# Eight ScalarE activations per diagonal replaced by one GpSimd multiplication

**Profile.** One profiled execution on the slowest core, in us unless ns is written; L12 is line 12 of the kernel. 1 busy time (PEld: TensorE's weight loads), 2 busy tenths in 40 slices (PEclk: granted clock), 3 DMA queues, 4 the chain that ended last, 5 costly groups with the idle time before them and its releaser, 6 DMA issues.

```text
span 777.7 us, 12430 instructions
## 1 busy us (share of the span) xinstructions
PE 717.4 (92%) x4936; PEld 465.1 (60%) x4936; DVE 390.2 (50%) x787; ACT 319.1 (41%) x788; POOL 145.9 (19%) x179
## 2 busy tenths in 40 slices
PE   4789879999999899999999899998999899998998
PEld 4667656556665566556665566555665566555654
DVE  6686747445574476451855383643836431453200
ACT  2303524545245513564135623466234543365240
POOL 5640441002410151001601051100611010000000
PEclk9899989999999999998999999999999999999999
DMA  9990051000250007000070006100000000000000
GB/s 256 350 274 32 5 148 57 1 1 1 74 167 2 1 22 219 0 1 1 22 219 0 1 2 198 41 2 2 11 21 1 0 12 21 1 1 1 20 11 30
DMA packets 36921, 43.36 MB, mean 56 GB/s; under 512 B 2560, under 2 KB 27264, under 8 KB 36608
## 3 DMA queue, kind: packets, MB, share of 16 engines
q1 hardware_dynamic: 36864, 42.57, 17.9%
HBM read 37.84 MB, written 4.72 MB: 55 GB/s over the span
## 4 chain that ended last, share of the span: by engine, by line
PE 81%; ACT 6%; DVE 5%; issue 4%; POOL 1%; DMA 1%; SPq 1%; ACTq 0%; DVEq 0%; POOLq 0%
PE bank L759 71%; PE bank L763 5%; PE bank L922 3%; PE bank L918 2%; ACT shared L418 2%; DVE nmax L564 1%; ACT L501 1%; DMA k_sb<-in_kT 1%; DVE shared L577 1%; ACT shared L407 1%; ACT k_sb L397 1%; ACT act_sb L392 1%; DVE dec L528 1%; DVE idec L539 1%; DVE idec L537 1%
## 5 line engine op out<-in xcount | busy, mean ns | idle before, releaser
L759 PE MATMUL bank<-xk_sb,wk_sb 128*128 128x384 f32 x384 | 138.5, 500 | 4.1 <-ACT act_sb L392 4.1
L759 PE MATMUL bank<-wv_sb,k_sb 128*128 128x384 f32 x384 | 141.2, 502 | 0.0
L564 DVE TENSOR_REDUCE nmax<-bank 128x1 f32<-128x128 f32 (+5 forms) x96 | 55.5, 619 | 115.9 <-PE bank L759 115.9
L759 PEld LDWEIGHTS bank<-xk_sb,wk_sb 128*128 128x128 f32 x384 | 68.4, 189 | 50.8 <-ACT act_sb L392 8.4
L759 PEld LDWEIGHTS bank<-wv_sb,k_sb 128*128 128x128 f32 x384 | 68.0, 191 | 39.2 <-issue 4.6
L407 ACT ACTIVATE shared<-bank,nmax 128x128 f32<-128x128 f32 (+5 forms) x96 | 59.9, 629 | 51.2 <-DVE nmax L564 50.9
L346 POOL TENSOR_TENSOR state<-state,carry 112x512 f32<-112x512 f32 x20 | 21.0, 1048 | 284.0 <-DVE state L609 158.5
L759 PE MATMUL bank<-xT_sb,wqk_sb 128*128 128x384 f32 x192 | 63.3, 487 | 0.2 <-ACT xT_sb L445 0.2
L763 PE MATMUL bank<-ident,shared 128*128 128x128 f32 x336 | 49.3, 279 | 14.7 <-ACT shared L418 9.0
L392 ACT ACTIVATE act_sb<-bank 128x384 f32<-128x384 f32 x64 | 31.4, 490 | 76.4 <-PE bank L759 76.4
L445 ACT COPY xT_sb<-bank 128x384 f32<-128x384 f32 x24 | 11.5, 478 | 124.4 <-PE bank L922 124.4
(11 more groups left out here) (87 smaller groups left out, 1047.4 us busy)
## 6 DMA issues: line engine op xcount, KB each, us to landing
rk_sb<-in_rk SPq DMA_DIRECT2D x24, 384.0 KB, 6.5
v_sb<-in_v SPq DMA_DIRECT2D x24, 256.0 KB, 6.9
w_sb<-in_wT SPq DMA_DIRECT2D x24, 227.5 KB, 4.3
r_sb<-in_rT SPq DMA_DIRECT2D x24, 224.0 KB, 4.5
k_sb<-in_kT SPq DMA_DIRECT2D x24, 224.0 KB, 5.7
out<-out_sb SPq DMA_DIRECT2D x24, 192.0 KB, 1.9
wk_sb<-in_w_k SPq DMA_DIRECT2D x1, 1536.0 KB, 10.8
wv_sb<-in_w_v SPq DMA_DIRECT2D x1, 1536.0 KB, 14.4
```

Source lines behind the costliest of these rows:

```text
L564: d.tensor_reduce(nmax[:, n:n + 1], scores(h, i, e)[:, 0:w], axis=AX.X, op=ALU.max, negate=True).then_inc(max_ready, 1)
L759: return nc.tensor.matmul(out, lhsT, rhs, start=start, stop=stop)
```

**Timings so far.**

| what | value |
|---|---|
| time, median of 3 | 779.38 us (777.35 to 779.46) |
| the profiled execution: time, span | 779.46 us, 777.7 us |
| mean granted TensorE clock | 0.984 |
| TensorE busy | 717.4 us (92%) |
| VectorE busy | 390.2 us (50%) |
| ScalarE busy | 319.1 us (41%) |
| GpSimd busy | 145.9 us (19%) |
| chain that ended last | PE 81%, ACT 6%, DVE 5%, issue 4%, POOL 1% |

**Reference program.**

```python
def _attn_ref(r, k, v, w, u):          # (4, 8, 768, 48)
    for t in range(S):
        cur = np.einsum('bhd,bhe->bhde', u[None] * k[:, :, t], v[:, :, t])
        y[:, :, t] = np.einsum('bhd,bhde->bhe', r[:, :, t], state + cur)
        state = w[:, :, t][..., None] * state + np.einsum('bhd,bhe->bhde', k[:, :, t], v[:, :, t])
    ...
# y, as (4, 768, 384), goes through:
# _moe_ref: 4 experts of causal attention (64 wide), the best 2 of 4 per token, gated and summed
# _moe2_ref: mixes each token with the one before, relu(xk @ w_k)**2 @ w_v, times sigmoid(xr @ w_r)
```

**Patch.**

`diagonal(n)` moves from ScalarE's program to GpSimd's. Instead of eight activations (identity times one head's bonus as scale), one multiplication of 128 x 1024 elements: the identity repeated over the heads, times the bonus repeated over the columns. Its waits are the same two. On GpSimd, diagonals 0 and 1 stand after the products and decays of chunk 1, later ones between the carries and products, and two of each half behind the decays of its last chunk.

```diff
--- before.py
+++ after.py
@@ -335,6 +335,16 @@
                 g.tensor_tensor(k_sb[:, :, lo:mid], k_sb[:, :, lo:mid], back[:, :, 0:HALF][:, :, ::-1], ALU.mult)
                 g.tensor_tensor(k_sb[:, :, mid:hi], k_sb[:, :, mid:hi], ion[:, :, 1:SEG], ALU.mult).then_inc(hats_ready, 1)
 
+            def diagonal(n):
+
+                pool.wait_ge(bonus_ready, n + 1)
+                if n >= 2:
+                    pool.wait_ge(y_psum, n - 1)
+                g.tensor_tensor(att[:, n % 2, :, :, :].rearrange("p h c x -> p c h x"),
+                                bc(ident[:, :].unsqueeze(1).unsqueeze(1), [P, PAIRS, 2, P]),
+                                bc(bonus[:, n % NC, :].rearrange("p (c h) -> p c h", h=2).unsqueeze(3), [P, PAIRS, 2, P]),
+                                ALU.mult).then_inc(diag_ready, 1)
+
             def carried(n):
 
                 c = n % NC
@@ -348,15 +358,21 @@
             for n in range(2):
                 products(n)
                 decayed(n)
+            pool.wait_ge(const_ready, 1)
+            diagonal(0)
+            diagonal(1)
             products(2)
             carried(0)
             decayed(2)
+            diagonal(2)
             carried(1)
             products(3)
             decayed(3)
             carried(2)
             products(4)
             decayed(4)
+            diagonal(3)
+            diagonal(4)
             products(5)
             decayed(5)
             for h in range(NHF - 1):
@@ -365,6 +381,7 @@
                 if has(h + 2):
                     products(n0 + 3)
                     decayed(n0 + 3)
+                diagonal(n0 + 2)
                 carried(n0 + 1)
                 if has(h + 2):
                     products(n0 + 4)
@@ -374,6 +391,8 @@
 
                     products(n0 + 5)
                     decayed(n0 + 5)
+                    diagonal(n0 + 3)
+                    diagonal(n0 + 4)
 
         @block.scalar
         def _(act):
@@ -417,29 +436,14 @@
                             act.wait_ge(oT_psum, h * STEPS + m)
                         a.copy(probT[:, j * P:(j + nj) * P], bank[:, 4 + K % 2, 0:nj * P]).then_inc(pt_ready, 1)
 
-            def diagonal(n):
-
-                act.wait_ge(bonus_ready, n + 1)
-                if n >= 2:
-                    act.wait_ge(y_psum, n - 1)
-                for x in range(H):
-                    i = a.activation(att[:, n % 2, x % 2, x // 2, :], ident[:, :], ACT.Copy, scale=bonus[:, n % NC, x:x + 1])
-                i.then_inc(diag_ready, 1)
-
             def linear_step(h, s):
                 n = HC * h + s
-                if s == 0:
-                    diagonal(n)
-                elif s == 2:
-                    diagonal(n)
                 if s < HC and n % NC < NC - 1:
                     U = updates_until(n)
                     act.wait_ge(ktok_psum, U + 1)
                     if U >= 2:
                         act.wait_ge(upd_psum, U - 1)
                     a.copy(ktok[:, U % 2, :, :].rearrange("p a r -> p (a r)"), bank[:, 4, 0:PAIRS * R]).then_inc(ktok_ready, 1)
-                if s == 0:
-                    diagonal(n + 1)
                 if s >= 1:
                     act.wait_ge(y_psum, n)
                     a.copy(xT_sb[:, :, (s - 1) * P:s * P], bank[:, 6, 0:F].rearrange("p (t x) -> p t x", t=KT)).then_inc(xT_ready, 1)
@@ -473,7 +477,6 @@
                         act.wait_ge(out_ready, h * HC)
                     a.activation(sg_sb[:, t, :], bank[:, r_bank(h, t), 0:F], ACT.Sigmoid).then_inc(r_ready, 1)
 
-            act.wait_ge(const_ready, 1)
             for s in range(L_STEPS):
                 linear_step(0, s)
             queries(0, 0)
```

**Effect.** The edit cost 2.6% of the run time.

The kernel took 799.24 us (797.15 to 800.88) after the change, against 779.42 us (777.35 to 780.23) for the kernel before measured beside it: a ratio of 1.0262, with a 95% interval of 1.0241 to 1.0282. It is slower, some 20 us, where 784.4 us was forecast in a range of 781 to 789.

The account below looks back on a forecast made before the run. TensorE was taken as the limit over most of the span, busy 92%. The sum was 779.4 + 4.0 (start) + 1.5 (gates) - 0.5 (first linear stage) = 784.4 us, 8 times in 10 between 781 and 789.

Parts of the forecast that it names:

- 0.5 us given back: First linear stage without filler matmuls, near 87 us: a mask waited 1.4 us for ScalarE; 0.5 us credited.
- ScalarE's relief is worth nothing: Steady linear stages: removing activations beside TensorE's gapless matmuls gives about nothing.
- The start, 4.0 us: Block 0's diagonal, now after GpSimd's chunk 1 products, delays the mask from 20.11 to near 24.1: +4.0 us.
- The gates, 0.2 us each: Seven later half sequences: two diagonals beside VectorE's small gate operations add 0.2 us each, 1.5 us in all.
- that slack as 1 us: At the gates: ScalarE needs VectorE's result at about 230.5 to load its table, with some 1 us to spare.

Follow-up runs that it names:

- the kernel with all three moves: The kernel with both moves, with diagonals 0, 1 and 2 made by ScalarE as in the kernel before: 782.3 us, ratio 1.0042.
- the kernel with both moves: Changed kernel with later halves' diagonal pairs before the last chunk's decays, and diagonals 3 and 4 waiting for the first gate's last operation: 785.53 us.

**Why the forecast had the direction right and the size wrong.**

The forecast said slower: 4.0 us at the start, 1.5 us at the gates, 0.5 us given back, 784.4 us in all. The kernel took 799.24 us, 20 us more than before. The main cause of the slowdown is contention between GpSimd and VectorE: 24 multiplications of 1024 columns by GpSimd keep VectorE's operations on SBUF from proceeding, and in seven of the eight halves two of them stand beside the gate, where VectorE's operations set the time. The number that shows it: with ScalarE still making the diagonals, and GpSimd doing the same multiplications into a tensor that nobody reads, the kernel took 798.07 us against 778.34.

- **ScalarE's relief is worth nothing: right.** The forecast gave no credit in the steady stages, because TensorE's matmuls followed each other there. With the pairs of diagonals moved to where they disturb nobody, two successive halves took 97.14 and 81.99 us from gate to gate, and 97.14 and 82.00 us with the 2.45 us blocks of activations in place. What the forecast credited, 0.5 us of a wait of 1.4 us in the first stage without filler matmuls, cannot be read: that wait is gone, but the granted clock differed in that stretch. The timeline of the kernel after shows TensorE's matmuls as dense as before:

```profile
190.03 0.57 PE L766 MATMUL bank<-ident,k_sb 112*128 112x112 f32 x4 [0.72 <-issue]
190.44 0.82 PE L762 MATMUL bank<-wv_sb,k_sb 128*128 128x384 f32 x2
190.64 0.53 ACT L446 COPY ktok<-bank 128x448 f32<-128x448 f32 x1 [0.71 <-PE bank L766]
191.19 1.16 PE L762 MATMUL bank<-r_sb,k_sb 48*128 48x128 f32 x16
192.29 1.56 PE L762 MATMUL bank<-wv_sb,k_sb 128*128 128x384 f32 x4
```

- **The start, 4.0 us: right in kind, a little high.** The chain was VectorE's mask, state copy, scan and reciprocals behind a later diagonal. The mask started at 23.09 instead of 20.11 us, 3.0 us late; by the last decays before the first gate it had grown to 3.6 us (58.68 against 55.06); the multiplication took 1.89 us, not the estimated 2.1 to 2.7. One thing was missed: the scan of chunk 2 collides with the pair by itself. With ScalarE making the diagonals and GpSimd doing the pair for nothing, the mask did not wait, but the scan lasted 5.04 us instead of 1.61, and the start was late all the same.
- **The gates, 0.2 us each: this term failed.** It was measured as about 2.5 us each, at six gates (the forecast counted seven; the last half has no pair): 14.8 us where 1.5 were forecast. The forecast took two gate operations of 0.68 and 0.71 us beside GpSimd, against 0.21 alone, and read them as operations slowed by half a microsecond. They were held operations: each had waited for a short GpSimd instruction to end. With an instruction of 1.89 us beside them the wait is up to 1.9 us, and it is paid by whatever operation of VectorE comes then. Here a lerp (VectorE's mix of a token with the one before it) stayed open for 4.61 us over four decays and a diagonal, and the next for 1.84 us, against 0.85 and 0.63. Of these 4.97 us 1.0 came back at once, because the two gate operations now ran alone in 0.20 and 0.19 us. Another 2.3 us were slack: in the kernel before the gate's values were ready at 229.44 and the exponential started at 231.76. The forecast had that slack as 1 us, because it took the table load to wait for them; in the kernel after the table was loaded from 242.31 on and the values were ready at 245.26. What is left, 1.7 us, moved the exponential, for which ScalarE then waited 1.70 us with its table loaded, and up to 0.8 us more were lost behind it. The Trainium skill, page "SBUF — State Buffer", section "Who interferes with whom", says it so: GpSimd's ports are VectorE's second pair, the pair is an exclusive lock held for an instruction, and a VectorE instruction with two SBUF inputs contends with a GpSimd instruction that reads SBUF. The trace agrees with it, but the hold here lasted longer than one instruction.
- **The first half's pair was not priced at all: the other step that failed.** Diagonals 3 and 4 stand behind the decays of chunk 4, beside the first gate. A comparison of 48 columns took 5.21 us instead of 0.23, and the first gate's exponential came 8.5 us late, 3.6 of which it owed to the start and 4.9 to the pair and the products pushed behind it. Only the halves after that one were in the sum, so these 4.9 us were put at nothing. The terms as the profiles show them are 3.6 at the start, 4.9 at the first gate, 14.8 at the next six and 0.5 at the last, 23.8 in all; a drop of TensorE's clock in the profile of the kernel before hides 3.3 of them.
- **It is where the work stands that costs.** With the pairs of the later halves before the decays instead of behind them, the kernel took 787.46 us, 11.8 us less than the changed kernel; between the quickest executions of both it is 14.5 us (782.61 and 797.15). With the first pair moved behind the first gate as well it took 785.53 us, which is not clearly less (quickest 783.05): the pair and the products behind it then held two operations of the first attention for 2.2 us. With the first three diagonals back on ScalarE too it took 782.3 us, against 778.79 for the kernel before.
- **It is not that GpSimd is busy.** With ScalarE making the diagonals and memsets of 1.51 us at the same 24 places of GpSimd's program, which read nothing, the kernel took 782.07 us against 778.34, and the lerps were as short as before (673 ns).

What stays open is how the ports are handed over. In the kernel before, a lerp that came up 0.25 us into the first decay got in after it. In the changed kernel one that came up at the same point was passed by three more decays and a diagonal, and with a wait of GpSimd between the decays and the diagonals, and one between the diagonals, it got in again. That kernel was no faster (800.01 us), because each diagonal then held a gate operation, and the loss moved from before the exponential to behind it. That it matters whether the diagonals follow the decays without a wait is shown; why the instructions behind the decays already decide what happens after the first decay is not. It was not followed either where the 0.5 to 0.8 us behind each exponential are lost. And the 3.5 us that the kernel with all three moves keeps were located in the first half but not split between its contention and its lower clock.

**What to carry to other kernels.**

Moving work to GpSimd because it is idle (19% busy here) is no gain by itself: look first whether the engine relieved is waited for, and then which VectorE instructions with SBUF operands stand beside the new work, for they can pay its whole length. A VectorE instruction in the trace that is longer than its twins beside GpSimd was here not slow but held, by 0.5 us beside decays of 0.7 to 1.0 us, by 1.7 us beside one diagonal of 1.89 us, and longest in a row of them without a wait (4.61 us instead of 0.85). Being held costs nothing by itself: beside the third diagonal of a half a scan was open for 3.2 us instead of 2.4, and once the pairs had been moved such halves took no longer than before (97.14 and 81.99 us). If such work must be on GpSimd, it belongs where VectorE waits for other engines: the same pairs, moved there, gave back 11.8 us by the medians.

**What the runs showed of the hardware.**

- VectorE held by GpSimd multiplications: a scan (5.04 us, 1.61 in the kernel before), two-operand operations of 48 columns (5.21 us, 0.23 before), and also operations with one SBUF operand beside the scalars, of 2 columns (1.09 us, 0.16 before) and 128 columns (1.85 us for two, 0.60 before). Not held beside a diagonal: masks that read PSUM (1.33 us for two, 1.36 before), copies from PSUM (0.41 us at 242.45, 0.41 before) and reductions of PSUM to `nmax` (0.49 us for two, at 66.04 in the kernel with both moves; 0.49 before). A reciprocal of 260 columns beside GpSimd's multiplication of the carry took 1.76 us (27.64 us in the kernel after), no more than the mean of its line, 1.77. That fits the division of the section of the Trainium skill named above, which lets an instruction with at most one SBUF input contend only in a two-port mode; whether the one-operand operations ran in such a mode the trace does not show. The small operations show that size does not matter.
- GpSimd is held in its turn: its multiplication of the carry took 1.98 to 2.00 us instead of 1.05 in the six places where it started while such a scan was open (109.49 us in the kernel after, the scan open from 107.41 to 110.64).
- Against memsets of GpSimd, two-operand operations ran free (0.21 us), but a copy of three columns from SBUF to SBUF was held for 4.18 us, over one decay and two memsets. The Trainium skill says in the same section that a GpSimd instruction that only writes does not contend with VectorE's second SBUF input, and that a copy can enter the two-port modes, which contend with GpSimd; the run agrees, though that this copy ran in such a mode is not shown.
- The hold is not limited to one instruction: 4.61 us is five GpSimd instructions in a row. The Trainium skill, same page, section "Summary: rules for kernel authors", lets the second one wait until the first finishes, and here the trace shows more.
- GpSimd's multiplication of 128 x 1024 float32 with both inputs repeated took 1.89 us, less than in proportion to its 384 columns in 1.00 us.
